# MLP's second product transposed, with the residual added at the eviction

**Profile.** The page is one execution under the profiler, slowest core; times in us unless marked ns, Lnnn a source line. Parts: engine busy times, 40 slices in busy tenths (PEclk is TensorE's granted clock), DMA queues, the critical chain, the costliest instruction groups (busy, mean ns, idle before and its releaser), DMA issues.

```text
span 1084.2 us, 27924 instructions
## 1 busy us (share of the span) xinstructions
PE 917.6 (85%) x10912; PEld 853.3 (79%) x10912; DVE 683.9 (63%) x1056; ACT 525.2 (48%) x897; POOL 541.4 (50%) x449
## 2 busy tenths in 40 slices
PE   2568787778777878768979899898999999999998
PEld 2457666667566757658979889798999999999998
DVE  6668999799979999879581744815522423423331
ACT  3467787678767878765341323314322322222220
POOL 5557877687868787546452423425324224133110
PEclk9879999899989999999999999999999999999999
DMA  8011212111211113023101020116011011010000
GB/s 284 2 33 38 59 35 61 34 54 39 61 33 41 52 55 110 17 67 124 45 30 59 7 80 0 57 52 218 8 37 45 7 36 44 7 36 22 8 15 22
DMA packets 36908, 55.13 MB, mean 51 GB/s; under 512 B 6464, under 2 KB 33344, under 8 KB 36800
## 3 DMA queue, kind: packets, MB, share of 16 engines
q1 hardware_dynamic: 36800, 53.59, 15.2%
HBM read 39.42 MB, written 14.16 MB: 49 GB/s over the span
## 4 chain that ended last, share of the span: by engine, by line
PE 46%; DVE 17%; issue 17%; POOL 15%; ACT 3%; DMA 0%; POOLq 0%; DVEq 0%; SPq 0%; ACTq 0%
PE bank L828 13%; PE bank L829 13%; PE bank L830 13%; POOL alo L1780 4%; POOL nat L1771 3%; DVE r L1257 3%; POOL beta_mask L1755 2%; POOL ksq L1750 2%; DVE turns L1253 1%; POOL ub_t L1787 1%; POOL nat L1774 1%; DVE z L1265 1%; DVE r L1255 1%; DVE turns L1251 1%; DVE zt L1071 1%
## 5 line engine op out<-in xcount | busy, mean ns | idle before, releaser
L1780 POOL TENSOR_TENSOR alo<-wfull,ahi 128x512 f16<-128x512 f32 x96 | 112.0, 1170 | 8.3 <-ACT ahi L1435 7.6
L1071 DVE TENSOR_TENSOR zt<-bank,const 128x512 f16<-128x512 f32 x144 | 98.9, 687 | 25.8 <-PE bank L655 23.6
L1384 DVE SCALAR_TENSOR_TENSOR h_lo<-bank,h_hi 128x384 fp32r<-128x384 f32 x96 | 53.2, 557 | 95.2 <-ACT h_hi L1701 95.2
L828 PE MATMUL bank<-w_hi,h_hi 128*128 128x384 f32 x288 | 97.4, 338 | 6.4 <-ACT h_hi L1701 6.4
L1435 ACT ACTIVATE trit<-bank 128x512 f16<-128x512 f32 x144 | 85.6, 594 | 32.7 <-PE bank L684 29.3
L828 PE MATMUL bank<-xn_hi,w_hi 128*128 128x384 f32 x288 | 97.4, 338 | 3.6 <-issue 2.6
L828 PE MATMUL bank<-wtok,z 128*128 128x384 f32 x288 | 97.6, 339 | 2.8 <-DVE z L1265 2.8
L1701 ACT ACTIVATE h_hi<-bank 128x384 fp32r<-128x384 f32 x96 | 47.2, 492 | 103.6 <-PE bank L830 103.6
L829 PE MATMUL bank<-xn_lo,w_hi 128*128 128x384 f32 x288 | 97.0, 337 | 0.0
L830 PE MATMUL bank<-xn_hi,w_lo 128*128 128x384 f32 x288 | 96.9, 336 | 0.0
L829 PE MATMUL bank<-wtok,z 128*128 128x384 f32 x288 | 96.8, 336 | 0.0
(11 more groups left out here) (175 smaller groups left out, 2928.8 us busy)
## 6 DMA issues: line engine op xcount, KB each, us to landing
kq<-k_tokens SPq DMA_DIRECT2D x24, 192.0 KB, 2.4
kq<-q_tokens SPq DMA_DIRECT2D x24, 192.0 KB, 2.5
vall<-v_tokens SPq DMA_DIRECT2D x4, 1152.0 KB, 11.9
vraw<-v_tokens SPq DMA_DIRECT2D x24, 192.0 KB, 2.8
x_attention<-y_t SPq DMA_DIRECT2D x24, 192.0 KB, 1.9
xn<-x_attention SPq DMA_DIRECT2D x4, 1152.0 KB, 5.7
x_second<-ut SPq DMA_DIRECT2D x24, 192.0 KB, 1.9
x<-x_second SPq DMA_DIRECT2D x8, 576.0 KB, 3.8
```

Of the source, the lines that this page charges most:

```text
L828: mm(dst, ah, bh, start=(start and k == 0), stop=False)
L1071: v.tensor_tensor(first_half(zt[lv], lv), compact(bank_z, lv), mask, ALU.mult).then_inc(z_sb, 1)
L1384: v.scalar_tensor_tensor(h_lo[:, f, :], banks[2 + f % 3][:, 0:TB], 0.0, h_hi[:, f, :].bitcast(F32), ALU.max, ALU.subtract).then_inc(hlo_ok, 1)
L1780: g_.tensor_tensor(alo[o % RING][part], wfull[u % 2][:, :, :], ahi[o % RING][part], ALU.subtract)\
```

**Old kernel.**

| what | before |
|---|---|
| median of three runs | 1086.84 us |
| the profiled execution, its span | 1084.2 us |
| TensorE matmul busy, instructions | 917.6 us (85%), 10912 |
| weight loads busy, instructions | 853.3 us (79%), 10912 |
| VectorE / ScalarE / GpSimd busy | 683.9 / 525.2 / 541.4 us |
| low half of the hidden tiles, VectorE, each | 557 ns, x96 |
| copy of a result tile, VectorE, each | 558 ns, x24 |
| load of one `x2` half (576 KB), issue to landing, median | 3.8 us, x8 |

**Reference program.**

```python
def _moe2_ref(x, g_ln, w_ch1, w_ch2):
    mu = np.mean(x, axis=-1, keepdims=True)
    var = np.mean((x - mu) ** 2, axis=-1, keepdims=True)
    xn = (x - mu) / np.sqrt(var + 1e-06) * g_ln
    ch = np.maximum(xn @ w_ch1, 0.0) @ w_ch2      # 384 -> 1536 -> 384
    return x + ch
```

**Change tried.** The second product of the MLP is made transposed: `w2` is the stationary operand and the hidden activations move, so a result tile is 128 channels x 384 tokens, as `x2` lies. VectorE adds `x2` while it evicts the tile from PSUM. The halves of `x2`, the identity in fp32r and the identity matmuls are gone. Before the first result tile TensorE no longer waits for all twelve hidden tiles; it waits for the last three one by one, as it comes to them. `x2` now stays in use until the block's last eviction, so its reload is issued behind that, and the output is written transposed, one 128 x 384 tile to a store, and put in order on the host.

```diff
             def block_io(n, i, more):      # SyncE
-                if more:
-                    wait(sp, x2lo_ok, n, 1, 1)
-                    wait(sp, xc_ok, n, 1, 1)
-                    load_x2(n + 2, i)
-                for t in range(TPB):
-                    wait(sp, o_ok, n, TPB, t + 1)
-                    j = (i * TPB + t) % 2
-                    sp.dma_start(out[n * TPB + t], o_t[j][:, :]).then_inc(o_st[j], 16)
+                for e in range(DT):
+                    wait(sp, o_ok, n, DT, e + 1)
+                    j = (i * DT + e) % 2
+                    if more and e == DT - 1:
+                        load_x2(n + 2, i)
+                    sp.dma_start(out[bass.ds(n, 1)].rearrange("n p d t -> (n p) d t")[:, e, :] if not isinstance(n, int)
+                                 else out[n][:, e, :], o_t[j][:, :]).then_inc(o_st[j], 16)
...
-            def result(m, o, t):           # TensorE
-
-                if t == 0:
-                    wait(pe, hhi_ok, m, 2 * FT, FT * (o + 1))
-                    wait(pe, hlo_ok, m, 2 * FT, FT * (o + 1))
-                    wait(pe, x2hi_ok, m, 2, o + 1)
-                    wait(pe, x2lo_ok, m, 2, o + 1)
-                if t == 2:
-                    wait(pe, o_ok, m, 2 * TPB, TPB * o + t - 1)
-                bank = banks[5 + (TPB * o + t) % 2]
-                tc = slice(t * P, (t + 1) * P)
-                products(bank[:, 0:HD], [(h_hi[:, f, tc], h_lo[:, f, tc], w2_hi[:, f, :], w2_lo[:, f, :])
-                                         for f in range(FT)], stop=False)
-                for d in range(DT):
-                    dst = bank[:, d * P:(d + 1) * P]
-                    mm(dst, x2_hi[o % 2][:, d, tc], ident_r[:, :], start=False, stop=False)
-                    x = mm(dst, x2_lo[o % 2][:, d, tc], ident_r[:, :], start=False, stop=(d == DT - 1))
+            def result(m, o, e):
+
+                if e == 2:
+                    wait(pe, o_ok, m, 2 * DT, DT * o + e - 1)
+                ec = slice(e * P, (e + 1) * P)
+                bank = banks[5 + (DT * o + e) % 2]
+                for f in range(FT):
+                    if e == 0 and f >= FT - 3:
+                        wait(pe, hhi_ok, m, 2 * FT, FT * o + f + 1)
+                        wait(pe, hlo_ok, m, 2 * FT, FT * o + f + 1)
+                    x = products(bank[:, 0:TB], [(w2_hi[:, f, ec], w2_lo[:, f, ec], h_hi[:, f, :], h_lo[:, f, :])],
+                                 start=(f == 0), stop=(f == FT - 1))
                 x.then_inc(o_mm, 1)
...
-            def result(m, o, t):           # VectorE
...
-                v.tensor_copy(o_t[j][:, :], banks[5 + j][:, 0:HD]).then_inc(o_ok, 1)
+            def result(m, o, e):
...
+                v.tensor_tensor(o_t[j][:, :], banks[5 + j][:, 0:TB], x2[o % 2][:, e, :], ALU.add).then_inc(o_ok, 1)
...
-            def x2_high(m, o):             # ScalarE, and its calls
-                wait(act, x2_ld[o % 2], m, 16, 16 * (o // 2 + 1))
-                wait(act, o_mm, m, 2 * TPB, max(TPB * (o - 1), 0))
-                cast(x2_hi[o % 2][:, :, :], x2[o % 2][:, :, :], x2hi_ok)
...
-            def x2_low(m, o):              # GpSimd, and its calls
-                wait(pool, x2hi_ok, m, 2, o + 1)
-                g_.tensor_tensor(x2_lo[o % 2][:, :, :], x2[o % 2][:, :, :], x2_hi[o % 2][:, :, :].bitcast(F32),
-                                 ALU.subtract).then_inc(x2lo_ok, 1)
```

More of the change, by code:

```diff
@@ L60, in delta_mix_mlp @@
     NB = B * S // TB
-    TPB = TB // P
     assert HD == DT * P and NCH % RING == 0 and NCH % 2 == 0 and H == 8 and D == 48
@@ L208, in end_b2 @@
                 sbc(f"gap_{floats}", [P, gap], F32)
[L211 to L218, removed]
+        x2 = [None] * 2
+        x2[1] = sbc("x2_1", [P, DT, TB], F32)
         w2raw = [sbc(f"w2raw{i}", [P, F * DT // 2], F32) for i in range(2)]
@@ L233, in delta_mix_mlp @@
         h_lo = sbc("h_lo", [P, FT, TB], F32R)
-        x2_buffers(0)
+        x2[0] = sbc("x2_0", [P, DT, TB], F32)
         xc = sbc("xc", [P, DT, TB], F32)
@@ L242, in delta_mix_mlp @@
         ones_r = sbc("ones_r", [P, P], F32R)
-        ident_r = sbc("ident_r", [P, P], F32R)
         std = sbc("std", [P, TB], F32)
         end_b2(up_to_w_ch)
-        o_t = [sbc(f"o_t{i}", [P, HD], F32) for i in range(2)]
+        o_t = [sbc(f"o_t{i}", [P, TB], F32) for i in range(2)]
         end_b2(up_to_xt)
@@ L346, in delta_mix_mlp @@
         x2_ld = [sem(f"x2_ld{i}") for i in range(2)]
-        x2hi_ok = sem("x2hi_ok")
-        x2lo_ok = sem("x2lo_ok")
         xs_ok = sem("xs_ok")
@@ L583, in _ @@
             for i in range(2):
-                sp.wait_ge(o_st[i], 16 * (NB * TPB // 2 + 1))
+                sp.wait_ge(o_st[i], 16 * (NB * DT // 2 + 1))
         @block.tensor
@@ L1007, in _ @@
             mix(B - 1, 0, 4)
-            pe.wait_ge(ones_ok, 2)
+            pe.wait_ge(ones_ok, 1)
             mean(0, 0)
@@ L1355, in _ @@
             v.tensor_scalar(ones_r[:, :], ident, 0.0, 1.0, ALU.mult, ALU.add).then_inc(ones_ok, 1)
-            v.tensor_copy(ident_r[:, :], ident).then_inc(ones_ok, 1)
             mlp_lo(0)
@@ L1385, in hidden @@
                                            ALU.max, ALU.subtract).then_inc(hlo_ok, 1)
-            def result(m, o, t):
-                j = (TPB * o + t) % 2
-                wait(dve, o_mm, m, 2 * TPB, TPB * o + t + 1)
-                wait(dve, o_st[j], m, 16 * TPB, 16 * ((TPB * o + t) // 2 + 1))
-                v.tensor_copy(o_t[j][:, :], banks[5 + j][:, 0:HD]).then_inc(o_ok, 1)
+            def result(m, o, e):
+                j = (DT * o + e) % 2
+                wait(dve, o_mm, m, 2 * DT, DT * o + e + 1)
+                wait(dve, o_st[j], m, 16 * DT, 16 * ((DT * o + e) // 2 + 1))
+                v.tensor_tensor(o_t[j][:, :], banks[5 + j][:, 0:TB], x2[o % 2][:, e, :], ALU.add).then_inc(o_ok, 1)
             def one_block(m, o, more):
@@ L1697, in hidden @@
             def hidden(m, o, tiles=range(FT)):
-                wait(act, o_mm, m, 2 * TPB, TPB * o)
+                wait(act, o_mm, m, 2 * DT, DT * o)
                 for f in tiles:
@@ L1708, in one_block @@
                     normal_hi(m, o + 1)
-                    if more2:
-                        x2_high(m, o + 2)
                     hidden(m, o + 1, range(FT // 3))
@@ L1716, in _ @@
             x2_sum_hi(0, 0)
-            x2_high(0, 0)
             mlp_hi(0)
@@ L1731, in _ @@
             hidden(0, 0, range(6, 9))
-            x2_high(0, 1)
             x2_sum_hi(0, 1)
@@ L1940, in one_block @@
                         x2_sum(m, o + 2)
-                        x2_low(m, o + 2)
                         x2_sum_lo(m, o + 2)
@@ L1950, in _ @@
             normal_lo(0, 0)
-            x2_low(0, 0)
             x2_sum(0, 1)
-            x2_low(0, 1)
             x2_sum_lo(0, 1)
@@ L2006 @@
     aps = [nc.dram_tensor(n, a.shape, F32, kind="ExternalInput").ap() for n, a in arrays.items()]
-    out = nc.dram_tensor("result", (B * S // P, P, H * D), F32, kind="ExternalOutput").ap()
+    out = nc.dram_tensor("result", (B * S // (H * D), P, H * D // P, H * D), F32, kind="ExternalOutput").ap()
     delta_mix_mlp(nc, *aps, out, B, H, D)
     r = run_bass_kernel_spmd(nc, [arrays], core_ids=[0])
-    return r.results[0]["result"].reshape(B, S, H * D)
+    return np.ascontiguousarray(r.results[0]["result"].transpose(0, 3, 2, 1)).reshape(B, S, H * D)
```

**After the run.** New time over old: 0.9847, so faster.

The kernel after takes 1069.37 us, the median of four runs (1067.40 to 1074.13), against 1087.14 us for four runs of the kernel before in the same series. The ratio is 0.9847, with a 95% interval of 0.982 to 0.9873: 17.8 us less.

The account below looks back on a forecast made before the run. TensorE was taken to set the MLP stage's pace. Seven blocks at 1.9 us (13.3), the last block's 3.15 and perhaps a microsecond at the start sum to 17 us saved: 1069.5 us, range 1065 to 1074.

Parts of the forecast that it names:

- Each result tile's six identity matmuls cost 0.65 us.: MLP result tiles on TensorE: a tile takes 6.92 us instead of 6.27, so 24 tiles' identity matmuls cost 15.6 us.
- The transposed product costs the same.: MLP second product on TensorE: transposed, it keeps 36 matmuls of the same size per result tile.
- The wait for the last hidden tile, 1.2 us a block, is covered.: Before the first result tile: TensorE's 1.2 us wait per block is covered, since nine tiles' products can go first.
- The layer norm's chain gives most of it back.: Before the variance: GpSimd's low half gets no earlier, TensorE sits about 1 us, the stretch gains 0.6 us instead of 1.85.
- the sum without a cap, 25 us: Whole MLP stage: 15.6 us of identity matmuls plus 8 x 1.2 us of waits; not all of it was expected.
- The first stretch of a block gains 0.6 us.: From hidden product's end to variance, in seven blocks: gains 0.6 us; with two further tiles at 0.65, 1.9 a block.
- The last block gains 3.15 us.: Last MLP block, without a variance: gains the 1.2 us wait plus three tiles at 0.65 us.
- The later x2 load hides.: Reload of x2, issued as the hidden product starts: takes 3.8 us, against 18.8 us before the next mean.
- A microsecond at the stage's start.: Start of the MLP stage: freed ScalarE and GpSimd time may give a microsecond.

**Why the prediction was right.**

The forecast was 1069.5 us, and the kernel takes 1069.37. The mechanism was right; that the numbers agree to 0.1 us is luck, since single runs of the kernel after lie between 1067.40 and 1074.13 us and some small terms were off in opposite ways. **The main cause is the identity matmuls that are gone.** With these alone left out of the kernel before (its output then lacks the residual), and everything else as it was, it took 1072.05 us against 1088.78 of the kernel before in that series, and the block period fell from 41.30 to 39.43 us; the whole change brings it to 39.42.

- *"Each result tile's six identity matmuls cost 0.65 us."* The rows give 0.67: from the start of the first of the six to the start of the matmul behind them there are 0.62 us, and that one is followed after 0.23 us instead of 0.174. In the second and third tile of a block all of that is gained, 1.34 us; in the first the layer norm's chain caps it, so that leaving them out shortened a block by 1.87 us and not by 2.0. The starts in the timeline of TensorE, kernel before, show the price of one, 0.11 us:

```profile
984.19 0.27 PE L991 MATMUL bank<-ident_r,x_hi 128*128 128x128 f32 x1
984.30 0.28 PE L992 MATMUL bank<-ident_r,x_lo 128*128 128x128 f32 x1
984.41 0.27 PE L991 MATMUL bank<-ident_r,x_hi 128*128 128x128 f32 x1
984.53 0.28 PE L992 MATMUL bank<-ident_r,x_lo 128*128 128x128 f32 x1
984.64 0.39 PE L959 MATMUL bank<-sq_hi,ones_r 128*128 128x384 f32 x1
984.87 0.34 PE L960 MATMUL bank<-sq_lo,ones_r 128*128 128x384 f32 x1
```

  The row's duration of 0.27 us is the pipeline's, not the price. For these short matmuls the weight load is a likely floor: the Trainium skill, page "TensorE: Matmul & The Clock Gate", section "LDWEIGHTS (loading the stationary operand)", puts a load at its columns divided by 1.2 GHz, which by estimate is 107 ns for 128, and the pitch of 0.11 us here agrees. The rows of the loads start 0.11 us apart too, though each is 0.19 us long. No run here changed the load alone, so that cause is argued and not shown.
- *"The transposed product costs the same."* It does: 384-column matmuls start every 0.173 to 0.174 us in both kernels, and a block has 108 of them in either result. Nothing shows that the transposition brought time by itself: without it, and with the identity matmuls left out, the period was 39.43 us against 39.42. It is what lets VectorE add x2 at the eviction. That eviction takes 557 ns, as the copy took 558.
- *"The wait for the last hidden tile, 1.2 us a block, is covered."* It is, but it was read too large. In the kernel before TensorE was idle there seven times, 6.4 us in all: 0.87 us in each of six blocks and 1.2 only in the last. The 1.2 us from the hidden product's end to the result tile hold the mean, 0.35 us, which stays. With 0.23 us for the restart behind each gap (in the chain the first matmul behind it takes 0.41 us, one in the stream 0.18) the wait was worth 6.4 + 7 x 0.23 = 8.0 us and not 8 x 1.2 = 9.6, and the stretch up to the variance had 8.3 - 6.6 = 1.7 us to gain and not 1.85. Neither enters the forecast for seven of the blocks, since the chain caps them.
- *"The layer norm's chain gives most of it back."* Right, and this is why the sum without a cap, 25 us, is not reached. The low half of the squares' sum ends 7.4 us behind the hidden product's end in one kind of block and 7.7 in the other, before as after, and the mean and the shorter tile take 6.6. TensorE idled 0.91 us at each of seven waits before, and 1.0 us at each of seven ahead of the variance after. With the tile-by-tile waits alone the kernel before took 1083.22 us, 5.6 us less. With them taken out of the kernel after it took 1071.46 us, and the block period went from 39.42 to only 39.46. The two parts draw on the same slack, so their gains in this stretch don't add. With the variance moved nine matmuls later the slack is no longer needed: TensorE never waits from the second block on, the period is 38.19 us, and the kernel took 1060.22 us.
- *"The first stretch of a block gains 0.6 us."* About right: 0.5 on the mean of the five blocks. The rows of the kernel after, to set against those of L959 and L960 above:

```profile
979.58 0.41 PE L948 MATMUL bank<-sq_hi,ones_r 128*128 128x384 f32 x1 [0.88 <-issue]
979.83 0.34 PE L949 MATMUL bank<-sq_lo,ones_r 128*128 128x384 f32 x1
```

  The variance's second matmul ends 8.7 us behind the hidden product's end before (985.21 - 976.48) and 8.1 after (980.17 - 972.08), 0.65 us sooner. In the other kind of block, where the low half comes 0.3 us later, it gains 0.35. With 1.34 from the other two tiles that makes 2.0 and 1.7 us, 1.88 on the mean, where 1.9 was forecast.
- *"The last block gains 3.15 us."* From the hidden product's end to the end of the span the traces have 25.1 us before and 21.65 after, 3.5 us: three tiles at 0.67, the wait of 1.2, and the restart of 0.23 behind it, which the reckoning left out.
- *"The later x2 load hides."* It does. GpSimd's low half of the sum of x2, which the mean needs, in the timeline of the kernel after:

```profile
958.40 1.02 POOL L1876 TENSOR_TENSOR xs<-x 128x384 f32<-128x384 f32 x1 [9.81 <-DMA x<-x_second]
...
961.14 1.02 POOL L1887 TENSOR_TENSOR xs_lo<-xs,xs_hi 128x384 fp32r<-128x384 f32 x1 [0.64 <-ACT xs_hi L1418]
```

  It is done at 962.16, and the mean runs at about 972, ten microseconds later. GpSimd now waits 9.8 us for the load, and that costs nothing.
- *"A microsecond at the stage's start."* This term did not show. From the first mean to the second centring the traces have 43.8 us before (727.6 to 771.4) and 43.6 after (732.2 to 775.8). A wait of 0.83 us ahead of the second mean, for the low half of the sum of x2, is gone. But the wait for the halves of the MLP's weights is 1.89 us instead of 1.06. In the trace of before, 3.4 us at half clock lie ahead of that wait, in the one of after behind it, which may be why it grew; no run shows it.

The pieces in the traces: 0.2 us in the first block, 12.8 in the seven with a variance (1.4, then 5 x 1.88, then 2.0), 3.5 in the last, 16.5 us in all. The forecast had 1, 13.3 and 3.15. The medians differ by 17.8 us, and their interval covers the 16.5.

**What to carry to other kernels.**

An extra product that only adds or moves data on the engine that sets the pace is worth its pitch, counted from the starts in the stream and not from the rows' durations; if another engine evicts the tile anyway, the addition can be free there, as it was here (557 ns against 558 for the copy). Before adding up the gains of a change with two parts, look at what the in-order engine waits for next: removed work and a removed wait ahead of one and the same dependency share its slack, and there it is paid out once (0.5 us a block here, alone or together); what lies behind the dependency is gained in full. When a wait moves instead of vanishing, put a few independent matmuls of the next product ahead of the dependent one: here nine of them, without any new work, took 1.23 us off each of seven blocks, 8.6 us, about half of what the whole change brought.

**What the runs showed that was not expected.**

- A gap of TensorE costs more than the idle time that the profile shows, even a short one. In the chain the first matmul behind a gap of 0.27 us took 0.42 us and one behind 0.88 us took 0.41, where the stream has 0.18. Most of the 0.23 us is overlap that is lost: in the stream a matmul starts 0.16 us before the one ahead of it has ended, and idle time is counted from that end. The rest is in the row itself: it is 0.41 us long instead of 0.34, and the next one starts 0.25 us behind it instead of 0.174. Taking the gap out, by moving the variance, shortened blocks with 0.88 us of idle time by 1.10 us and those with 1.19 by 1.43. The granted clock was 1.00 on both sides of the gap, so this is no matter of the clock.
- In the MLP's first block the granted clock fell for a while, in the kernel before and in the kernel after. The windows of the kernel after (busy us of each engine, then the granted clock):

```profile
757.20:763.50 6.30, 4.50 (x26) 4.18 (x25) 4.46 (x4) 5.00 (x6) 2.03 (x2) 1.00 0.01 6
764.50:767.90 3.40, 3.40 (x13) 3.40 (x12) 2.81 (x2) 0.49 (x1) 0.00 (x0) 0.50 0.00 0
767.90:775.00 7.10, 7.10 (x43) 7.10 (x42) 2.23 (x4) 2.59 (x6) 1.02 (x1) 1.00 0.01 2
```

  From 764.5 to 767.9 us it is 0.50, the 1.2 GHz level, and matmuls start every 0.32 us instead of 0.174. Ahead of it TensorE had been busy for 4.5 of 6.3 us, waiting for the halves of the weights. The gaps of a microsecond in the regular blocks left the clock at 1.00. By these two pitches the spell costs 3.4 x (1 - 0.174 / 0.32) = 1.6 us, an estimate. The kernel before has one of the same length (749.2 to 752.6 us, clock 0.50), so it hardly enters the difference between the two. The kernel before with the waits tile by tile has one as well (about 752.2 to 755.7 us); the traces of the other three kernels have none and are 1.1 to 2.1 us shorter in the first block (42.4, 41.7 and 41.7 us). With one trace of each, what brings it on stays open.
- Two executions can differ by several microseconds in stages whose code is the same: the first mean of the MLP started between 727.6 and 732.4 us in the six profiled executions. The two latest (732.4 and 732.2) have the lowest mean clock, 0.967 and 0.965, but the highest clock, 0.976, goes with 729.6 and not with the earliest, so the clock is not all of it. A change in one stage is better measured from marks inside it.
